# The first pair's centroid copies, the rounding of x, and the spread of the balancing rounds in a fused attention and expert kernel

## What was changed

The second half of the centroid copy goes from ScalarE to VectorE, which reads a second transpose in another PSUM bank; three filler matmuls stand behind the transposes. The query and key logits of pair 0 go to two banks and VectorE takes each half when it is there. The low half of the first queries moves from VectorE to GpSimd. The rounding of an earlier pair's x stands behind the step's high halves on ScalarE, and that of the last pair but one moves, with its low half on GpSimd, from the last attention steps into the rational layer. The eight rounds go to quarters 0, 1, 2, 3, 5, 6, 8 and 9 of expert 0 in place of 0 to 7.

```diff
+        ROUND_AT = (0, 1, 2, 3, 5, 6, 8, 9)
...
+                if isinstance(m, int) and m == 1:
+                    sp.wait_ge(k_lo, 1)
...
             pe.transpose(ps[0:D, 7, 0:P], centn, ident[:]).then_inc(cn_T, 1)
+            pe.transpose(ps[0:D, 6, 0:P], centn, ident[:]).then_inc(cn_T, 1)
+            keep_clock(3)
...
+                    bank = 6 if which and isinstance(m, int) and m == 0 else 7
...
-            for r in range(2):
-                act.activation(cB[r * D:(r + 1) * D, :, r, :],
-                               ps[0:D, 7, 0:P].rearrange("d (h r c) -> d h r c", h=H // 2, r=2)[:, :, r, :],
-                               ACT.Copy).then_inc(cn_ready, 1)
+            act.activation(cB[0:D, :, 0, :],
+                           ps[0:D, 7, 0:P].rearrange("d (h r c) -> d h r c", h=H // 2, r=2)[:, :, 0, :],
+                           ACT.Copy).then_inc(cn_ready, 1)
...
-                if s == 1 and current and not (isinstance(pair, int) and pair < 2):
-                    x_hi(pair - 2)
                 exists, g1, r1, t1 = behind(pair, s)
...
+                if s == 1 and current and not (isinstance(pair, int) and pair < 2):
+                    x_hi(pair - 2)
...
-                if s == 11 and current and not nxt:
-                    x_hi(pair - 1)
...
-                if c == 0 and f == 7:
-                    x_hi(NP - 1)
+                if c == 0 and f in (1, 7):
+                    x_hi(NP - 2 + f // 7)
...
+            dve.wait_ge(cn_T, 2)
+            dve.tensor_copy(cB[D:P, :, 1, :],
+                            ps[0:D, 6, 0:P].rearrange("d (h r c) -> d h r c", h=H // 2, r=2)[:, :, 1, :]
+                            ).then_inc(cn_ready, 1)
...
-            dve.wait_ge(q_hi, 1)
-            dve.scalar_tensor_tensor(out=QL[:], in0=Qraw[:], scalar=SCALE, in1=QH[:].bitcast(F32),
-                                     op0=ALU.mult, op1=ALU.subtract).then_inc(q_lo, 1)
-            assign(0, 0)
+            for which, g in ((0, slice(2, 4)), (1, slice(0, 2))):
+                dve.wait_ge(logits_done, which + 1)
+                dve.tensor_reduce(top[:, :, g], lg0[which][:, :, g, :], AX.X, ALU.max).then_inc(arg_step, 1)
+                dve.wait_ge(arg_step, which + 1)
+                dve.tensor_tensor(rows[:, :, g, :], lg0[which][:, :, g, :], top[:, :, g].unsqueeze(3).to_broadcast([P, QT, 2, NC]),
+                                  ALU.is_equal).then_inc(first_equal, 1)
...
-                            if r < SINK:
-                                sinkhorn_round(r)
-                                r += 1
+                            if 4 * (s - 1) + q in ROUND_AT:
+                                sinkhorn_round(ROUND_AT.index(4 * (s - 1) + q))
...
+            queries_lo(0)
...
             steps(emit, opening=2)(pool)
+            x_lo(NP - 2)
```

More of the change, by code:

```diff
@@ L195, in build @@
         logits_done = sem("logits_done")
+        first_equal = sem("first_equal")
         arg_step, arg_ranked = sem("arg_step"), sem("arg_ranked")
@@ L574, in logits @@
                         keep_clock_on_scores((5, 6)[which], 1)
-                    last = pe.matmul(ps[:, 7, col:col + 2 * NC], tile[:, t * P:(t + 1) * P],
+                    bank = 6 if which and isinstance(m, int) and m == 0 else 7
+                    last = pe.matmul(ps[:, bank, col:col + 2 * NC], tile[:, t * P:(t + 1) * P],
                                      cB[:].rearrange("p h r c -> p (h r c)")[:, bass.ds((m % (H // 2)) * 2 * NC, 2 * NC)],
@@ L1149, in assign @@
                 rows = OH[:].rearrange("p t (g x) -> p t g x", g=4)[:, :, :, 0:NC]
-                first = isinstance(m, int) and m == 0
                 if p == 0:
@@ L1156, in assign @@
                     at_least(dve, onehot_T, m * 2)
-                    if first:
-                        dve.wait_ge(zero_ready, 1)
                     dve.tensor_tensor(rows, lg, top[:].unsqueeze(3).to_broadcast([P, QT, 4, NC]),
@@ L1288, in _ @@
             dve.tensor_tensor(KL[:], Kraw[:], KH[:].bitcast(F32), ALU.subtract).then_inc(k_lo, 1)
-            dve.wait_ge(q_hi, 1)
-            dve.scalar_tensor_tensor(out=QL[:], in0=Qraw[:], scalar=SCALE, in1=QH[:].bitcast(F32),
-                                     op0=ALU.mult, op1=ALU.subtract).then_inc(q_lo, 1)
-            assign(0, 0)
+            lg0 = [ps[:, bank, 0:4 * QT * NC].rearrange("p (t g c) -> p t g c", t=QT, g=4) for bank in (7, 6)]
+            rows = OH[:].rearrange("p t (g x) -> p t g x", g=4)[:, :, :, 0:NC]
+            dve.wait_ge(zero_ready, 1)
+            for which, g in ((0, slice(2, 4)), (1, slice(0, 2))):
[4 more added lines that the diff above has]
+                                  ALU.is_equal).then_inc(first_equal, 1)
             dve.wait_ge(desc_in, 16)
-            dve.wait_ge(arg_step, 2)
-            rows = OH[:].rearrange("p t (g x) -> p t g x", g=4)[:, :, :, 0:NC]
+            dve.wait_ge(first_equal, 2)
             dve.tensor_tensor(rows, rows, desc[:].unsqueeze(1).unsqueeze(1).to_broadcast([P, QT, 4, NC]),
@@ L1428, in first_expert @@
                 gate_exponent()
-                r = 0
                 for kind, s in expert_plan(0):
@@ L1477, in queries_lo @@
                 pool.wait_ge(q_hi, m + 1)
-                pool.wait_ge(q_scaled, m)
+                pool.wait_ge(q_scaled, m + 1)
                 lo_part(QL[:], QLw[:], QH[:]).then_inc(q_lo, 1)
@@ L1552, in emit @@
                     values((pair + 1) * 2, 0, pair + 1)
-                if s == 11 and not nxt:
-                    x_lo(pair - 1)
+            queries_lo(0)
             pool.wait_ge(desc_in, 16)
```

## The computation

```python
# clustered attention, B,H,S,D = 2,8,768,64, 16 centroids per head
q_assign = argmax(q_n @ c_n.T); k_assign = argmax(k_n @ c_n.T)      # normalized rows
scores = where(q_assign == k_assign, (q @ k.T) / sqrt(D), -1e9)
x = softmax(scores) @ v                         # then reshaped to 1536 x 512
# rational layer, 512 -> 2048 -> 512
h = x @ w_in
g = (a0 + a1*h + a2*h**2 + a3*h**3) / (1 + |b0||h| + |b1|h**2 + 1e-6)
x = g @ w_out
# 8 experts, balanced gates
P = exp(x @ w_gate - max)
for _ in range(8):                              # the balancing rounds
    P /= P.sum(1) + 1e-9;  P /= P.sum(0) + 1e-9;  P *= N / E
for e in range(8):
    out += P[:, e] * (relu(x @ w1[e]) @ w2[e])
```

## The kernel as it stood

| what | value |
|---|---|
| median of 3 runs | 1522.95 us |
| profiled execution, its own time | 1522.89 us |
| its span | 1520.6 us |
| TensorE busy | 1512.5 us (99%) |
| VectorE, ScalarE, GpSimd busy | 1028.1, 562.4, 557.4 us |
| share of TensorE in the chain that ended last | 97% |
| TensorE idle 0 to 10 us, 10 to 20 us, 20 to 30 us | 1.96, 0.44, 0.71 us |
| TensorE idle 100 to 230, 230 to 330, 420 to 600 us | 0.38, 0.82, 0.56 us |
| granted clock 7.40 to 8.75 us, and 12.30 to 13.00 us | 1.00, 1.00 |

### Profiler output for the unedited kernel

The page is one execution under the profiler, slowest core; times in us unless marked ns, Lnnn a source line. Parts: engine busy times, 40 slices in busy tenths (PEclk is TensorE's granted clock), DMA queues, the critical chain, the costliest instruction groups (busy, mean ns, idle before and its releaser), DMA issues.

```text
span 1520.6 us, 23760 instructions
## 1 busy us (share of the span) xinstructions
PE 1512.5 (99%) x7861; PEld 1356.1 (89%) x7861; DVE 1028.1 (68%) x1711; ACT 562.4 (37%) x1122; POOL 557.4 (37%) x402
## 2 busy tenths in 40 slices
PE   9999999999999999999999999999999999999999
PEld 8999998888888888999999898989989998989897
DVE  7888888999889564465656555556655555565655
ACT  7889888787776311111111111111111111111111
POOL 4456652000002226954334343252442433434310
PEclk9999999999999999999999999999999999999999
DMA  5777765000001001011011010110101101101002
GB/s 150 188 179 195 190 162 167 0 1 1 1 15 42 28 15 39 18 42 43 28 42 42 24 46 14 41 41 28 41 14 41 41 28 41 31 24 55 14 14 83
DMA packets 74724, 84.00 MB, mean 55 GB/s; under 512 B 6800, under 2 KB 53040, under 8 KB 74672
## 3 DMA queue, kind: packets, MB, share of 16 engines
q1 hardware_dynamic: 74672, 83.33, 19.8%
HBM read 54.65 MB, written 3.19 MB: 38 GB/s over the span
## 4 chain that ended last, share of the span: by engine, by line
PE 97%; DVE 1%; issue 0%; ACT 0%; POOL 0%; POOLq 0%; ACTq 0%; DVEq 0%
PE ps L838 12%; PE ps L839 12%; PE ps L837 11%; PE ps L713 9%; PE ps L711 9%; PE ps L712 9%; PE ps L618 4%; PE ps L634 4%; PE ps L748 3%; PE ps L749 3%; PE ps L662 3%; PE ps L750 3%; PE ps L663 3%; PE ps L661 3%; PE ps L600 2%; PE ps L601 2%
## 5 line engine op out<-in xcount | busy, mean ns | idle before, releaser
L1417 DVE SCALAR_TENSOR_TENSOR acc<-ps,gate,acc 128x512 f32<-128x512 f32 x372 | 278.9, 750 | 187.9 <-PE ps L839 187.9
L839 PE MATMUL ps<-w2h,hl 128*128 128x512 f32 x744 | 290.5, 390 | 0.0
L838 PE MATMUL ps<-w2l,hh 128*128 128x512 f32 x744 | 290.4, 390 | 0.0
L837 PE MATMUL ps<-w2h,hh 128*128 128x512 f32 x744 | 289.4, 389 | 0.0
L1053 ACT ACTIVATE hh<-ps 128x384 fp32r<-128x384 f32 x256 | 119.8, 491 | 374.5 <-PE ps L713 209.4
L1380 DVE SCALAR_TENSOR_TENSOR hl<-ps,hh 128x384 fp32r<-128x384 f32 x256 | 141.2, 553 | 101.9 <-ACT hh L1053 95.8
L1102 ACT ACTIVATE p1s<-ps 128x384 f32<-128x384 f32 x56 | 27.6, 492 | 455.3 <-PE ps L713 455.3
L839 PEld LDWEIGHTS ps<-w2h,hl 128*128 128x128 f32 x744 | 139.6, 188 | 29.2
L838 PEld LDWEIGHTS ps<-w2l,hh 128*128 128x128 f32 x744 | 139.6, 188 | 28.1
L837 PEld LDWEIGHTS ps<-w2h,hh 128*128 128x128 f32 x744 | 139.7, 188 | 27.8
L1614 POOL TENSOR_SCALAR w1h<-raw 128x1792 fp32r<-128x1792 f32 x28 | 47.9, 1710 | 288.2 <-PE ps L713 287.8
(11 more groups left out here) (190 smaller groups left out, 3227.6 us busy)
## 6 DMA issues: line engine op xcount, KB each, us to landing
raw<-in_w SPq DMA_DIRECT2D x64, 256.0 KB, 3.1
raw<-in_w SPq DMA_DIRECT2D x32, 512.0 KB, 3.5
K<-KH SPq DMA_DIRECT2D x30, 192.0 KB, 2.9
Q<-QH SPq DMA_DIRECT2D x30, 192.0 KB, 3.5
win_raw<-in_w_in SPq DMA_DIRECT2D x16, 256.0 KB, 4.0
Kraw<-in_kT SPq DMA_DIRECT2D x8, 384.0 KB, 3.1
Qraw<-in_qT SPq DMA_DIRECT2D x8, 384.0 KB, 3.7
vraw<-in_v SPq DMA_DIRECT2D x8, 384.0 KB, 4.2
```

The lines of the kernel that those rows point to most:

```text
L837: pe.matmul(o, lh, w2hi[:, fh, :], start=(fh == 0), stop=False)
L838: pe.matmul(o, lh, w2lo[:, fh, :], start=False, stop=False)
L839: last = pe.matmul(o, ll, w2hi[:, fh, :], start=False, stop=(fh == 1))
L1417: dve.scalar_tensor_tensor(out=acc[:, tt, :], in0=y, scalar=g, in1=acc[:, tt, :], op0=ALU.mult, op1=ALU.add).then_inc(y_added, 1)
```

## A guess before measuring

TensorE was taken to bound the kernel, idle for 8.1 us of 1520.6. Opening 0.3, attention 0.3 and expert 0 0.5 sum to 1.1 us gained, giving 1521.9 us; range 1520.7 to 1523.3 us.

## On the chip

The edit hardly moved the run time (-0.2%).

The kernel after took 1521.43 us (median of 18 runs, 1520.69 to 1522.24). Beside it the kernel before took 1525.22 us (median of 18, 1522.84 to 1526.51), not the 1522.95 us of its first three runs. The ratio is 0.998 with a 95% interval of 0.9973 to 0.9986: a small gain that is clear of the noise, 3.0 us by the ratio and 3.8 us between the medians.

What follows compares the result with a forecast made beforehand.

Steps and rivals of the forecast that it cites:

- The starting point, 1522.95 us: Whole kernel: the time of the kernel before, from which a gain of 1.1 us was to give 1521.9 us.
- within 0.2%: Whole kernel: a time within 0.2% of the kernel before, counted as no change; chance 0.93.
- nothing for the rational layer: Rational layer: the rounding moved there takes a ScalarE slot where TensorE has work queued, so it costs nothing.
- The clock in the opening: Opening: three fillers may keep 2.4 GHz, chance one in two; otherwise 0.2 to 0.5 us worse; 0.3 us gain expected.
- way to slower: Opening and rational layer: clock low, falling again for 3.7 us, moved rounding starves the layer's start; 1526.5 us; slower, chance 0.04.
- The one-hot rows in halves: Opening: halving VectorE's chain hides roughly 0.5 us; with the clock held, transposes come at about 11.5 us, 0.8 us earlier.
- The rounds in expert 0: Expert 0: spreading the rounds lets VectorE catch up, so TensorE's 0.6 us wait for hl returns 0.5 us.
- The roundings of x: Attention: rounding x behind ScalarE's high halves returns about 0.3 us of TensorE's 1.8 us in six waits.

## Review

### Why the prediction was right and wrong

**The main cause.** The change wins its time in two main parts. The larger is the opening. In 24 of 55 executions of the kernel before, TensorE's clock rose late: they took 1525.49 us in the median, the others 1523.23. In the profiled kernel before it rose from 1.2 to 2.4 GHz between 5 and 6.1 us; in the traces of three variants at the upper level it stayed at 1.2 GHz up to 14.5 to 17 us, and the first scores start at 16.6 to 17.3 us instead of 14.3. (For the 24 executions themselves this is inferred from their times and from the missing record of a fall.) Of 18 executions of the kernel after, none was at the upper level. With the old opening put back into the changed kernel, 6 of 11 executions were back there (median 1524.20 us, the other five 1521.65); with only the opening changed, none of 11 was. Three filler matmuls behind the centroid transpose look like a needed part of it: without them 3 of 10 executions of the changed kernel took 1524.49 us or more, while alone in the old kernel they still left 2 of 11 at 1525.15 us or more. With four fillers taken away ahead of the transpose in the old kernel, all 11 executions took 1524.95 us or more. In the mean over the executions the opening is worth 1.3 to 1.7 us: with it alone 1523.01 us against 1524.31 for the kernel before; with all but it 1523.14 us against 1521.43 for the whole change, the latter pair not timed together. Such a mean hangs on how often the late rise happens to come. The other part is the spread of the balancing rounds, 1.1 us at either level: with it alone the median of the executions without the late rise went from 1523.18 to 1522.16 us. The moved roundings of x add about 0.5 us.

**The starting point, 1522.95 us.** The prediction took the median of three runs (1525.36, 1522.95 and 1522.84 us) as the kernel's time. This is the step that failed. The three were draws from two levels, two from the lower and one from the upper, and the profile was of a lower one. The forecast of 1521.9 us lies within 0.5 us of the measured 1521.43 us, but for that reason the gain came out at 1.1 us where 3.0 us were measured by the ratio, and "within 0.2%" sits at the edge of the measured interval (0.14 to 0.27% faster). That the time itself came so close is in part luck. The sum of +0.3 us for the opening, +0.3 for the attention, nothing for the rational layer and +0.5 for expert 0 stands against -0.2, +0.5, -0.1 and +1.1 us in the two traces, errors of both signs; and a base taken from good executions fits a kernel after that has no others, which the prediction didn't foresee.

**The clock in the opening, 0.3 us expected.** By the prediction's own odds (one in two for 0.8 us, one in two for a loss of 0.2 to 0.5) it is 0.15 to 0.3 us. The prediction weighed whether three fillers would keep the clock from the fall at 8.75 us, and gave it one in two; it priced the fall at half of the eleven fillers behind it. The fillers did stop the fall (the eleven took 2.18 us instead of 3.72), and it paid nothing in the profiled execution: the first scores came at 14.49 us instead of 14.26. In that execution the fall had lain over fillers, which were nearly all slack, since the one-hot rows were ready only 0.4 us before the fillers let the transposes start. In others the fall seems to have cost time: 9 of the 31 executions with a recorded fall have a mean clock of 0.998 in place of 0.999 and took 1524.09 us in the median against 1523.11 (none of these nine was profiled). The costliest case was the other one, a clock that had not yet risen, where the 24 logit matmuls ran at half pace too and VectorE behind them waited. The prediction named a low clock only as its way to slower, and did not see that the kernel before was paying for it already in nearly half of its executions; its rows show only an execution in which the clock had risen in time.

**The one-hot rows in halves.** Their transposes were to come 0.8 us earlier if the clock held. It held, and they came 0.2 us later, with the rows themselves ready at 12.43 instead of 11.95 us. From the last logits to the finished rows VectorE took 2.9 us instead of 3.0. The halves saved 0.4 us (two half operations of 0.36 us behind the last logits instead of two whole ones of 0.56), but the multiply by the ranks took 0.84 instead of 0.56 us: GpSimd, which now computes the low half of the queries, was copying K at that moment. In an execution of the changed kernel without the three fillers behind the transposes, where the clock rose late and GpSimd had finished by then, the multiply took 0.56 us. The rest was lost ahead: the three fillers at 1.2 GHz held the logits to 6.39 us from 6.08, and the first twelve logit matmuls took 1.78 us instead of 1.50. The Trainium skill, page "SBUF — State Buffer", section "SBUF: two separate sides", describes a port pair that VectorE and GpSimd share by an exclusive lock when a VectorE operation reads two inputs from SBUF; the multiply is such a one, and the trace agrees in part. The multiply was delayed by 0.28 us, but the copy that had begun before it had 0.42 us left, so the wait was shorter than the page's lock for the whole of an instruction would make it; no run here isolates the lock.

**The rounds in expert 0, 0.5 us expected, 1.1 us measured.** The mechanism was right: VectorE needs 2.7 us for a quarter with a round and TensorE 2.1 us for its matmuls, so eight in a row build a lag, and gaps let it catch up. The size was put at half of what was measured, because it was read from the list of waits (0.6 us for hl). The starts of the matmuls tell more: between 545 and 548.5 us they fall 1.1 us behind an even step of 0.17 us, and from the first matmul of expert 0 to its first output the kernel after is 1.1 us shorter.

**The roundings of x, 0.3 us expected, about 0.5 us measured.** The prediction took six waits for the low halves, 1.8 us in all, and gave 0.3 us back by putting the rounding behind ScalarE's high halves. The mechanism was right, at one place only. Five of the six waits are in both traces, three in the first pair and two of 0.59 and 0.15 us at the end of the last, where the moved rounding had stood in a free slot of ScalarE. The sixth was behind the rounding. Before, the rounding (XTh) ran ahead of the high halves (PTh), and TensorE waited:

```profile
220.99 0.84 ACT L920 ACTIVATE XTh<-xsum 128x768 fp32r<-128x768 f32 x1
...
221.73 0.87 ACT L943 ACTIVATE PTh<-ps 128x384 fp32r<-128x384 f32 x2
...
222.96 0.92 PE L634 MATMUL ps<-ident,Pb 128*128 128x128 f32 x6 [0.39 <-DVE PTl L1197]
```

After, the high halves come first, and the wait is gone:

```profile
221.25 0.87 ACT L949 ACTIVATE PTh<-ps 128x384 fp32r<-128x384 f32 x2
...
221.99 0.86 ACT L928 ACTIVATE XTh<-xsum 128x768 fp32r<-128x768 f32 x1
...
222.68 0.82 PE L643 MATMUL ps<-ident,Pb 128*128 128x128 f32 x6
```

TensorE was 0.26 us behind the kernel before just ahead of this place and 0.28 us ahead of it behind it. This wait stands in the traces of all five kernels that keep the old order, the kernel before among them, and in none of the three with the new one. The rounding that moved into the rational layer wasn't free: a wait of 0.16 us for gl stands there in all three kernels with the move and in none without it. The roundings weren't timed alone. The changed kernel with the old opening gains 0.5 to 0.8 us more than the spread alone does, each against the kernel before on its own chip and at like level (1523.49 to 1521.65 and 1525.80 to 1524.20 us, against 1523.18 to 1522.16 and 1525.31 to 1524.24 us), with only three to eight executions behind each median of a changed kernel.

### What to carry to other kernels

Look at the spread of the times before the median: two clusters mean that one program runs in two ways, and a profile shows only one of them. Filler matmuls at the start are worth their place when they make a late rise of the clock rare; judge them by how many executions fall to the upper cluster, not by the trace of a good one. And a producer that is a little slower than its consumer is best interleaved with gaps before the lag reaches the end of the buffers.

### What the runs showed of the hardware

TensorE starts at 1.2 GHz, and the moment of its rise isn't fixed by the program: one and the same opening ran its three fillers in 0.77 us in one trace and in 1.31 us in another, and in the profiled executions the rise came between 4 and 7 us in good ones and between 14.5 and 17 us in bad ones. The Trainium skill, page "TensorE: Matmul & The Clock Gate", section "What's actually happening", says that the window in which the chip judges TensorE's activity runs freely and isn't reset by a kernel's start, and that the moment of the rise varies by about half a microsecond either way for that reason. The traces agree that it varies, but by more: by over 2 us between two traces of one opening, and by some 10 us between the levels.

A recorded mean clock of 1.000 was the mark of the executions above 1524.9 us, and 0.997 to 0.999 that of those below 1524.5 us, for all 55 executions of the kernel before: a late rise leaves no record, an early rise with a later short fall does. The mark doesn't carry over to a kernel whose clock rises early and doesn't fall: 17 of the 18 executions of the kernel after, all of them good, have a mean of 1.000 too. In an opening, the length of the matmuls is the thing to read (eleven of 384 columns in 2.2 us or in 3.9 us), not the clock column.

An idle microsecond where TensorE could do nothing useful cost 2.0 us later: with four fillers fewer ahead of the transpose the median of the undisturbed executions was 1525.45 us, against 1523.49 us for the good executions of the kernel before beside it. The kernel before had 14 good executions of 23 there; with the idle microsecond none of 11 was good.
